# Attention scores in four corners of the PE array, placed right behind mixing

## The diff under test

A head's scores still come from the rows of its half (`half`), but go to the columns of its pair's parity: four corners (0, 0), (64, 64), (64, 0), (0, 64) in a row, the halves in two banks. A window's scores now lie in columns 256 to 447 of a pair of banks, one of which also takes its turned probabilities and its mix, so copies and turning wait for masking. The slots of windows, the lags of block 1 and the order of heads in the probabilities follow; a unit with an edge window is masked by four instructions instead of two.

```diff
 def window_at(b, v):
-    return 5 + 3 * v if b == 0 else 10 + 46 * v // (BW - 1)
+    return 5 + 7 * v // 2 if b == 0 else 10 + 3 * v
...
-EXP_LAG, SUM_LAG, DIV_LAG, TURN_LAG, MIX_LAG = 1, 2, 3, 6, 7
+EXP_LAG, SUM_LAG, DIV_LAG = 1, 2, 3
+TURN_LAG, MIX_LAG = (6, 5), (7, 6)
...
+def passed(b, k, lag):
+    return BW * b + sum(window_at(b, v) + lag <= k for v in range(BW))
...
 def masks(u):
-    return sum(2 if any(unit_kinds(n)) else 1 for n in range(u + 1))
+    return sum(4 if any(unit_kinds(n)) else 1 for n in range(u + 1))
+
+def heads():
+    for g in range(PAIRS // 2):
+        for e, h in ((0, 0), (1, 1), (1, 0), (0, 1)):
+            yield 2 * g + e, h, PAIRS // 2 * h + g
...
-        ws_ps, wo_ps = [bank[6], bank[0]], [bank[7], bank[1]]
+        w_ps, wo_ps = [ps67, ps01], [bank[7], bank[1]]
+        WS = PAIRS * QB
...
             def window_scores(b, v, k):
                 pe.wait_ge(w_masked, v)
+                pe.wait_ge(w_probT, passed(b, k, TURN_LAG[b]))
...
                 if k >= LATE:
                     pe.wait_ge(g21_ready, PB * b + PB - 1)
-                for n in range(PAIRS):
-                    for h in range(0, 128, D):
-                        q0 = QW * n
-                        mm = pe.matmul(ws_ps[k >= LATE][h:h + QB, KEYS * n:KEYS * n + KEYS], wqk[h:h + D, v % 2, q0:q0 + QB],
-                                       wqk[h:h + D, v % 2, q0 + QB:q0 + QW], start=True, stop=True)
+                    pe.wait_ge(h12_ready, PB * b + PB - 1)
+                for n, half, at in heads():
+                    h, r0, q0 = D * half, QB * (n % 2), QW * n
+                    c0 = N * half + WS + KEYS * (at % (PAIRS // 2))
+                    mm = pe.matmul(w_ps[k >= LATE][r0:r0 + QB, c0:c0 + KEYS], wqk[h:h + D, v % 2, q0:q0 + QB],
+                                   wqk[h:h + D, v % 2, q0 + QB:q0 + QW], start=True, stop=True)
                 mm.then_inc(ws_done, 1)

             def window_turn(b, v, k):
                 pe.wait_ge(w_prob, v + 1)
                 pe.wait_ge(wx_taken, v)
+                pe.wait_ge(w_masked, passed(b, k - 1, 0))
...
             def window_take_x(b, v):
                 act.wait_ge(wo_done, v + 1)
+                k = window_at(b, v % BW) + MIX_LAG[b]
+                act.wait_ge(w_masked, passed(b, k, 0))
...
-                for v in windows_due(b, k, MIX_LAG):
+                for v in windows_due(b, k, MIX_LAG[min(b, 1)] + 1):
                     window_take_x(b, v)
...
                 if any(kinds):
-                    for w, kind in enumerate(kinds):
-                        dve.scalar_tensor_tensor(
+                    for half in range(2):
+                        for w, kind in enumerate(kinds):
+                            g = PAIRS // 2
+                            at = PAIRS * half + g * w
+                            dve.scalar_tensor_tensor(
```

More of the change, by code:

```diff
@@ L313, in build @@
         ident = sb("ident", P + 128, [128, 128])
[L314 to L317, removed]
+        mask = sb("mask", P + 640, [128, 3, 2, KEYS])
+        nmax = sb("nmax", P + 2944, [128, PR, 2 * PAIRS])
+        prcp = sb("prcp", P + 3072, [128, PR, 2 * PAIRS])
+        rows = sb("rows", P + 3200, [128, PR, 2 * PAIRS])
         A = G
@@ L327, in build @@
         low1 = hl[:, HR - 1, :, :]
-        probe = sb("prob", A, [128, PR, 2, PAIRS, KEYS + 1])
-        prob = probe[:, :, :, :, 0:KEYS]
+        probe = sb("prob", A, [128, PR, 2 * PAIRS, KEYS + 1])
+        prob = probe[:, :, :, 0:KEYS]
         A += PR * 2 * PAIRS * (KEYS + 1) * 4
-        probT = sb("probT", A, [KEYS, 2, 2, PAIRS, 128])
+        probT = sb("probT", A, [KEYS, 2, 2 * PAIRS, 128])
         A += 2 * 2 * PAIRS * 128 * 4
-        mask0 = sb("mask0", A, [128, 2, PAIRS, KEYS])
+        mask0 = sb("mask0", A, [128, 2 * PAIRS, KEYS])
         assert A + 2 * PAIRS * KEYS * 4 <= H
@@ L471, in windows @@
                         load_window_qk(w)
-                for w in windows_due(b, k, MIX_LAG - 6):
+                for w in windows_due(b, k, MIX_LAG[min(b, 1)] - 6):
                     if w % BW >= 2:
                         load_window_v(w)
-                for w in windows_due(b, k, MIX_LAG + 3):
+                for w in windows_due(b, k, MIX_LAG[min(b, 1)] + 3):
                     if w % 2 == 1:
@@ L665, in scores @@
                 for w in range(2):
-                    for n in range(PAIRS):
-                        for h in range(0, 128, D):
-                            q0 = QW * n
[L669 to L672, removed]
+                    for n, half, at in heads():
+                        h, r0, q0 = D * half, QB * (n % 2), QW * n
+                        c0 = N * half + KEYS * (PAIRS // 2 * w + at % (PAIRS // 2))
+                        mm = pe.matmul(s_ps[u % 2][r0:r0 + QB, c0:c0 + KEYS],
+                                       qk_sb[h:h + D, u % QR, w, q0:q0 + QB],
+                                       qk_sb[h:h + D, u % QR, w, q0 + QB:q0 + QW], start=True, stop=True)
                 mm.then_inc(s_done, 1)
@@ L678, in turn_prob @@
                     pe.wait_ge(probT_ready, u)
[L679 to L682, removed]
+                for at in range(2 * PAIRS):
+                    mm = pe.transpose(t_ps[0:KEYS, 128 * at:128 * at + 128], prob[:, u % PR, at, :], ident[:, :])
                 mm.then_inc(pt_done, 1)
@@ L691, in mix @@
                     for n in range(PAIRS):
-                        for h in range(0, 128, D):
+                        for half in range(2):
+                            h, r0 = D * half, QB * (n % 2)
                             c0 = 128 * n + h
                             o0 = PAIRS * QB * w + QB * n
+                            at = PAIRS * half + PAIRS // 2 * w + n // 2
                             mm = pe.matmul(o_ps[u % 2][h:h + D, o0:o0 + QB], v_sb[:, u % VR, w, c0:c0 + D],
-                                           probT[:, u % 2, w, n, h:h + QB], start=True, stop=True)
+                                           probT[:, u % 2, at, r0:r0 + QB], start=True, stop=True)
                 mm.then_inc(pv_done, 1)
@@ L730, in window_mix @@
                 for n in range(PAIRS):
-                    for h in range(0, 128, D):
+                    for half in range(2):
+                        h, r0 = D * half, QB * (n % 2)
                         c0 = 128 * n + h
                         mm = pe.matmul(wo_ps[k >= LATE][h:h + D, QB * n:QB * n + QB], wv[:, w % 2, c0:c0 + D],
-                                       wprobT[:, n, h:h + QB], start=True, stop=True)
+                                       wprobT[:, PAIRS // 2 * half + n // 2, r0:r0 + QB], start=True, stop=True)
                 mm.then_inc(wo_done, 1)
             def windows(b, k):
-                for v in windows_due(b, k, TURN_LAG):
+                for v in windows_due(b, k, TURN_LAG[min(b, 1)]):
                     window_turn(b, v, k)
-                for v in windows_due(b, k, MIX_LAG):
+                for v in windows_due(b, k, MIX_LAG[min(b, 1)]):
                     window_mix(b, v, k)
@@ L817, in project @@
                             pe.wait_ge(w_masked, early(b, 0))
-                            pe.wait_ge(w_probT, early(b, TURN_LAG))
-                            pe.wait_ge(wx_taken, early(b, MIX_LAG))
+                            pe.wait_ge(w_probT, early(b, TURN_LAG[b]))
+                            pe.wait_ge(wx_taken, early(b, MIX_LAG[b]))
                         elif b >= 1:
@@ L982, in normalize @@
                 pool.wait_ge(rcp_ready, u + 1)
-                p = prob[:, u % PR, :, :, :].rearrange("p w n k -> p (w n) k")
+                p = prob[:, u % PR, :, :]
                 pool.tensor_tensor(p, p, prcp[:, u % PR, :].unsqueeze(2).to_broadcast([128, 2 * PAIRS, KEYS]),
@@ L1066, in exps @@
                 act.wait_ge(max_ready, u + 1)
[L1067 to L1071, removed]
+                for at in range(2 * PAIRS):
+                    p = prob[:, u % PR, at, :]
+                    a = act.activation(p, p, ACT.Exp, bias=nmax[:, u % PR, at:at + 1], scale=-1.0)
                 a.then_inc(exp_ready, 1)
@@ L1077, in take_probT @@
                     act.wait_ge(pv_done, u - 1)
-                act.copy(probT[:, u % 2, :, :, :], t_ps[0:KEYS, :].rearrange("p (w n q) -> p w n q", w=2, n=PAIRS))\
+                act.copy(probT[:, u % 2, :, :], t_ps[0:KEYS, :].rearrange("p (n q) -> p n q", n=2 * PAIRS))\
                     .then_inc(probT_ready, 1)
@@ L1099, in window_take_probT @@
                 act.wait_ge(wo_done, v)
-                k = window_at(b, v % BW) + TURN_LAG
+                k = window_at(b, v % BW) + TURN_LAG[b]
                 act.copy(wprobT[:, :, :], wo_ps[k >= LATE][0:KEYS, :].rearrange("p (n q) -> p n q", n=PAIRS))\
@@ L1105, in window_take_x @@
                 act.wait_ge(wo_done, v + 1)
+                k = window_at(b, v % BW) + MIX_LAG[b]
+                act.wait_ge(w_masked, passed(b, k, 0))
                 if v >= 4 and v % 2 == 0:
```

(47 more changed lines are left out.)

## What the kernel has to compute

```python
# q, k, v: (4, 8, 768, 64), mem_k, mem_v: (4, 8, 8, 64), float32
for c in range(nc):
    ...
    scores = scale * np.matmul(q_c, k_full.transpose(0, 1, 3, 2))
    scores = scores - np.max(scores, axis=-1, keepdims=True)
    a = np.exp(scores)
    a = a / (np.sum(a, axis=-1, keepdims=True) + 1e-09)
    out[:, :, c_start:c_end] = np.matmul(a, v_full)
x = np.ascontiguousarray(attn_out.transpose(0, 2, 1, 3)).reshape(B * S, H * D)   # 3072 x 512
h = x @ w_in;  g = h - np.tanh(h);  x = g @ w_out            # 512 -> 2048 -> 512
h = x @ w_in;  g = np.maximum(h, 0.0) + alpha * np.minimum(h, 0.0);  out = g @ w_out
```

## Where the time went without the edit

| | before |
|---|---|
| median of 3 runs | 1086.12 us |
| profiled execution, its own time | 1087.4 us |
| its span | 1085.2 us |
| TensorE matmuls (PE) | 1042.7 us, 96% |
| VectorE (DVE) | 851.2 us, 78% |
| ScalarE (ACT) | 711.3 us, 66% |
| GpSimd (POOL) | 514.5 us, 47% |

### One profiled run, no edit

How to read it: one execution, slowest core, us unless ns; L and a number is a source line. 1 busy time by engine, 2 the same in 40 slices (tenths; PEclk the granted TensorE clock), 3 DMA queues, 4 the chain that set the end, 5 groups by cost and what they waited for, 6 DMA issues and landing times.

```text
span 1085.2 us, 18358 instructions
## 1 busy us (share of the span) xinstructions
PE 1042.7 (96%) x5760; PEld 838.0 (77%) x5760; DVE 851.2 (78%) x1287; ACT 711.3 (66%) x1351; POOL 514.5 (47%) x562
## 2 busy tenths in 40 slices
PE   6879999898999999999999999999899999999998
PEld 5657777776777787888878888866788888888886
DVE  5789888796788887867769588799588789588783
ACT  5665566493656567666677577596477697577763
POOL 5767886008776700589701755202655304655000
PEclk9899999999999999999999999999999999999999
DMA  9936887965867879576776433565433675433663
GB/s 324 312 113 219 245 252 225 287 192 169 281 210 247 269 221 279 159 246 203 239 258 210 156 100 97 183 214 163 155 115 95 219 223 178 156 98 113 194 213 102
DMA packets 191534, 215.16 MB, mean 198 GB/s; under 512 B 19152, under 2 KB 166608, under 8 KB 191440
## 3 DMA queue, kind: packets, MB, share of 16 engines
q1 hardware_dynamic: 191440, 213.99, 63.5%
HBM read 167.78 MB, written 46.14 MB: 197 GB/s over the span
## 4 chain that ended last, share of the span: by engine, by line
PE 77%; DVE 7%; POOL 5%; DMA 4%; SPq 2%; ACT 2%; issue 2%; ACTq 0%; DVEq 0%
PE ps L751 24%; PE ps L753 23%; PE ps L752 23%; POOL wr L1010 3%; PE ps L710 2%; DVE hl L1473 2%; PE ps L733 2%; DMA wraw<-w_scr 1%; DMA qk_sb<-in_qk 1%; PE ps L722 1%; DVE wr L1393 1%; DVE xraw L970 1%; SPq L565 1%; DVE s L1462 1%; POOL prob L984 1%
## 5 line engine op out<-in xcount | busy, mean ns | idle before, releaser
L1010 POOL TENSOR_TENSOR wr<-wraw,wr 128x256 fp32r<-128x256 f32 x380 | 361.0, 978 | 449.5 <-ACT wr L1132 448.0
L1473 DVE TENSOR_TENSOR hl<-s,hl 128x512 fp32r<-128x512 f32 x336 | 234.3, 712 | 65.7 <-ACT hl L1206 64.8
L751 PE MATMUL ps<-xs,wr 128*128 128x512 f32 x672 | 271.1, 403 | 12.1 <-POOL wr L1010 5.5
L751 PE MATMUL ps<-hl,wr 128*128 128x512 f32 x672 | 267.1, 398 | 8.7 <-DVE hl L1473 6.8
L752 PE MATMUL ps<-hl,wr 128*128 128x512 f32 x676 | 265.0, 392 | 0.0
L753 PE MATMUL ps<-xs,wr 128*128 128x512 f32 x672 | 264.1, 393 | 0.0
L753 PE MATMUL ps<-hl,wr 128*128 128x512 f32 x672 | 263.1, 392 | 0.0
L752 PE MATMUL ps<-xs,wr 128*128 128x512 f32 x664 | 260.1, 392 | 0.0
L1132 ACT CAST wr<-wraw 128x512 fp32r<-128x512 f32 (+1 forms) x354 | 206.1, 595 | 74.4 <-DMA wraw<-w_scr 52.4
L1206 ACT CAST hl<-s 128x512 fp32r<-128x512 f32 x336 | 201.3, 621 | 42.0 <-PE ps L753 39.1
L751 PEld LDWEIGHTS ps<-hl,wr 128*128 128x128 f32 x672 | 126.9, 189 | 47.5 <-issue 21.4
(11 more groups left out here) (76 smaller groups left out, 1126.2 us busy)
## 6 DMA issues: line engine op xcount, KB each, us to landing
wraw<-w_scr SPq DMA_DIRECT2D x384, 128.0 KB, 2.7
wraw<-in_w SPq DMA_DIRECT2D x288, 128.0 KB, 2.4
wr<-l_scr SPq DMA_DIRECT2D x192, 128.0 KB, 2.9
quarter<-in_w SPq DMA_DIRECT2D x36, 512.0 KB, 4.4
w_scr<-quarter SPq DMA_DIRECT2D x32, 512.0 KB, 4.3
l_scr<-wr SPq DMA_DIRECT2D x96, 128.0 KB, 2.3
wqk<-in_qk SPq DMA_DIRECT2D x32, 320.0 KB, 3.1
wv<-in_v SPq DMA_DIRECT2D x32, 192.0 KB, 3.6
```

Source lines behind the costliest of these rows:

```text
L751: pe.matmul(ps, w_hi, x_hi_, start=first, stop=False, skip_group_check=True)
L1010: pool.tensor_tensor(wr[:, n % WR, LO, :], wraw[:, n % WR, LO, :], wr[:, n % WR, HI, :].bitcast(F32), ALU.subtract).then_inc(w_lo, 1)
L1473: dve.tensor_tensor(hl[:, m % HR, LO, :], src[:, :], hl[:, m % HR, HI, :].bitcast(F32), ALU.subtract).then_inc(g_lo, 1)
```

## On the chip

The kernel now needs 1.2% more time.

The kernel takes 1099.22 us (median of 4 runs, 1098.14 to 1100.1) against 1086.38 us: a ratio of 1.0119, interval 1.01 to 1.0138, 12.8 us slower. The prediction was 1077.5 us with a range to 1088.

A forecast was written before the change was run, and what follows sets the result against it. The prediction took TensorE to bound the kernel where the change acts. It summed 1086.1 - 10.6 (window scores) - 0.5 (first stage) + 2.5 (new waits) = 1077.5 us, with a range of 1070 to 1088 us.

The forecast's parts named there:

- TensorE bounds, so what scores save comes off the end: Window scores: nearly every nanosecond saved on TensorE shortens the run; 0.33 us a window, 10.6 us over 32 windows.
- The other engines have room; 2.5 us go back: VectorE and ScalarE have room, GpSimd and weight transfers follow close behind TensorE; 2.5 us of the saving is lost.
- Windows run seven slots later: First block: windows run seven slots later, listed among what stands against the saving, with no size of its own.
- The new waits: Copying x out and turning now wait for the masked scores; counted within the 2.5 us taken back.
- The strongest counter-case: Small matmuls start no faster in four corners, and waits on masked scores cost about 0.15 us a window each: 1091 us.
- The two old corners already overlap, and four would halve the pace: A window's scores: 0.81 us, 0.10 a head; halved pace gives about 0.40, taken as 0.48 for weight loads and shape changes.
- Changes between array shapes stay equal in number: Scores move from behind turning to behind mixing; one place per pair before and after, so no change in number.
- the first stage: A unit's scores took 1.46 us there; with transfer waits and four masking instructions for edge units, 0.5 us saved.

## Looking back

### Why the prediction was wrong

The main cause: the change did make TensorE's own work shorter, by about 14 us, and lost some 27 us, most of it to waits that its new order and slots put behind other engines' work. The cause was tested: three changes of order on VectorE, GpSimd and ScalarE, with every matmul left as it was, brought the kernel from 1099.2 to 1086.8 us, level with the kernel before. That is 12.4 of the 27 us; the rest is read from the timelines and was not undone by a run.

- **TensorE bounds, so what scores save comes off the end.** This step failed. Scores fell from 0.81 to 0.49 us in 32 windows and turning from 0.52 to 0.36 us in 27 of them: some 14 us saved, more than the 10.6 predicted. The kernel became 12.8 us longer, so some 27 us were lost.
- **The other engines have room; 2.5 us go back.** This is the term that was mis-sized, by an order of magnitude. Room was read from busy shares of a stretch in the middle of block 0 (VectorE 7 of 40 us free), but the waits are made by order. Summed from start to start, turnings wait 16 us more than before, mixings 6 us, and the first product that needs the copied y 2 us. Some 10 of the turnings' 16 us lie in block 1. The holes also cost clock: behind a hole of 4 us the granted clock stood at 0.50, the lower level of 1.2 GHz, and the stretch of 2 us there held 6 matmul records. The rest of the 27 us was not split further.
- **Windows run seven slots later.** The prediction said it and gave it no place in VectorE's order. The last two scores fell among block 0's closing work: scores of 175.57 were masked at 180.62. ScalarE's exponential, the copy of x behind it and the next turning waited in line (4.1 us); the last division held back the sums of a weight job, its storing and loading, and so a copy of y (3.1 us, before 1.2). Masking that window ahead of the closing work gave back 2.7 us alone, and 6.7 us with the job's sums ahead of the division. The first repair alone moved part of the wait to the second: the wait for y rose from 3.1 to 4.2 us.
- **The new waits.** The copy of x stands a slot later in block 0, and in block 1 the turning a slot earlier, so a turning now often finds the copy undone, since it stands behind an exponential. Copying first gave back 5.5 us alone. The strongest counter-case, 0.15 us a window and 1091 us, named such waits and sized them at about a fifth: 22 us over 32 windows is 0.7 us each, part of it the closing work and the divisions on GpSimd.
- **The two old corners already overlap, and four would halve the pace.** The number was right (0.48 us forecast, 0.49 measured) by luck, for its reason was not. It took 0.10 us a head as the pace of two corners in full overlap; with two corners at a time in two banks the scores took 0.51 us, 0.06 a head, with two corners in one bank 0.81. The banks do it, and the four corners add 0.02 us. TensorEngine Tiling (Array Packing) of the Trainium skill says, in "Gotcha 1: PSUM Pressure", that different row tiles cannot access the same bank at once; these three numbers agree.
- **Changes between array shapes stay equal in number.** True, but turning with dense work behind it takes 0.36 us and with scores behind it 0.52, which over 27 windows was 4 us of the gain left out. In the first stage 0.2 us were saved at the first dense matmul, where 0.5 was forecast.

What stays open: the run with repaired orders is level and not 14 us faster. Mixings that wait for ScalarE's copy of the turned probabilities (4.8 us in block 0) and turnings that wait for GpSimd's division (4.5 us in block 1) remain in it. No run removed the second. The first fell to 0.7 us when the windows of block 0 stood four slots earlier, alone 1091.45 us; that was not tried together with the new orders. That the copy of x waits for masking at all, because scores and x share a bank, was not undone either.

### What to carry to other kernels

Where one engine is the bottleneck and works in line with three others, a saving on it is worth what the next wait in line leaves: follow one item through every engine's program order at its new place, above all at a block's end, and not the engines' free shares. When work moves, look at what stands ahead of its followers on each engine, and at what stands behind them there (here a division that held back weights). Removing one wait can hand its time to the next, so try repairs together before judging either.

### What the runs showed of the hardware

Two small matmuls in different rows of the array, 64x64 with 96 columns in float32, ran at 0.81 us for eight heads when both halves wrote to one bank, and at 0.51 us when each half wrote to its own, both times with two corners in turn. Four corners in a row instead of two, with two banks, made that 0.49 us.
